# A ring of six row quarters, later routing steps, and sums and differences of half the row tiles from TensorE

## The edit

`yrec` becomes a ring of six quarters. For row tiles 6 to 11 of each batch, TensorE multiplies A's columns by the matrix twice, and B's columns by the matrix and by its negative, in products of 274 columns that add up to A+B and A-B in PSUM; ScalarE writes them straight to `yrec` and `logits` in three copies a tile. `combine` keeps tiles 0 to 5. The differences of the second stage of butterflies stay in `xin`, which is therefore released later. The remainder of the gate weights is taken one step later, `route`'s second and third part move one step later inside the butterflies, the squares are made earlier, and in half 1 ScalarE rounds the next batch's weight pieces behind the pairs 0 to 3 in place of 2 to 5. Not shown: the third matrix in `rowm`, filled once by VectorE as the negative of the second, and the constants of semaphores that follow from it.

```diff
--- before.py
+++ after.py
@@ -23,8 +23,9 @@
 R2 = 0.5 ** 0.5
 WCH = 512
 DEPTH = 4
-RING = 5
+RING = 6
 NORMS = ROWTILES + 1
+APART = 6
 NCOL = HALF + 1 + E
 
 
@@ -229,11 +230,11 @@
 
         with ExitStack() as sa:
             xin = [sb(f"xin{h}", [P, 3 * 8 * P], f32, sa) for h in range(2)]
-            wsum = sb("wsum", [P, 3 * 8 * P], f32, sa)
+            wsum = sb("wsum", [P, 3 * 4 * P], f32, sa)
             tsum = sb("tsum", [P, 12 * P], f32, sa)
             arena = sb("arena", [P, ARENA * P], f32, sa)
             vt = [sb(f"vt{h}", [P, VCOLS + 3], f32, sa) for h in range(2)]
-            rowm = sb("rowm", [P, 2, 2, NCOL], f32, sa)
+            rowm = sb("rowm", [P, 2, 3, NCOL], f32, sa)
             ab = sb("ab", [P, 2 * QUARTER // 2, 2, NCOL], f32, sa)
             ab_mid = sb("ab_mid", [1, NCOL], f32, sa)
             yrec = sb("yrec", [P, RING * QUARTER, REC], f32, sa)
@@ -326,7 +327,12 @@
 
             CONSTS = 16 * 3
             BF = 20
-            CB = 4 * 4 + 1
+            CB = 4 * 2 + 1
+            RB = APART + 3 * (ROWTILES - APART)
+
+            def copies(b, i):
+
+                return b * RB + (RB if i == -1 else i + 1 if i < APART else APART + 3 * (i + 1 - APART))
             RT = 21
 
             def home(b, s):
...
@@ -553,29 +559,28 @@
 
                     x8 = xin[h][:, :]
                     lo, hi = view(x8, 0, [(8 * P, 3), (1, 4 * P)]), view(x8, 4 * P, [(8 * P, 3), (1, 4 * P)])
-                    w8 = wsum[:, :]
-                    add(nc.vector.tensor_tensor(view(w8, 0, [(8 * P, 3), (1, 4 * P)]), lo, hi, ALU.add))
-                    last = nc.vector.tensor_tensor(view(w8, 4 * P, [(8 * P, 3), (1, 4 * P)]), lo, hi, ALU.subtract)
-                    last.then_inc(butterfly, 1)
+                    w4 = wsum[:, :]
+                    add(nc.vector.tensor_tensor(view(w4, 0, [(4 * P, 3), (1, 4 * P)]), lo, hi, ALU.add))
+                    add(nc.vector.tensor_tensor(hi, lo, hi, ALU.subtract))
+                    between(2)
                     dve.wait_ge(butterfly, prior + 6)
-                    dve.sem_inc(x_used[h], 1)
-                    between(2)
                     low_part(batch, 4 * h)
 
                     dve.wait_ge(planes_used[h], batch + 1)
                     ubase = (18 if h == 0 else 24) * P
                     a4 = arena[:, :]
                     add(nc.vector.tensor_tensor(view(tsum[:, :], 0, [(2 * P, 3), (1, 2 * P)]),
-                                                view(w8, 0, [(8 * P, 3), (1, 2 * P)]), view(w8, 2 * P, [(8 * P, 3), (1, 2 * P)]), ALU.add))
+                                                view(w4, 0, [(4 * P, 3), (1, 2 * P)]), view(w4, 2 * P, [(4 * P, 3), (1, 2 * P)]), ALU.add))
                     add(nc.vector.tensor_tensor(view(a4, ubase + 2 * P, [(6 * P, 3), (3 * P, 2), (1, P)]),
-                                                view(w8, 0, [(8 * P, 3), (P, 2), (1, P)]),
-                                                view(w8, 2 * P, [(8 * P, 3), (P, 2), (1, P)]), ALU.subtract))
-                    b_ = [view(w8, (4 + i) * P, [(8 * P, 3), (1, P)]) for i in range(4)]
+                                                view(w4, 0, [(4 * P, 3), (P, 2), (1, P)]),
+                                                view(w4, 2 * P, [(4 * P, 3), (P, 2), (1, P)]), ALU.subtract))
+                    b_ = [view(x8, (4 + i) * P, [(8 * P, 3), (1, P)]) for i in range(4)]
                     f, g = tsum[:, 6 * P:9 * P], tsum[:, 9 * P:12 * P]
                     f, g = (v.rearrange("p (k m) -> p k m", m=P) for v in (f, g))
                     add(nc.vector.tensor_tensor(f, b_[1], b_[3], ALU.subtract))
                     add(nc.vector.tensor_tensor(g, b_[1], b_[3], ALU.add))
                     low_part(batch, 4 * h + 1)
+                    between(3)
                     dve.wait_ge(butterfly, prior + 10)
                     c0, c1 = (view(tsum[:, :], i * P, [(2 * P, 3), (1, P)]) for i in range(2))
                     xb = (12 if h == 0 else 42) * P
@@ -586,6 +591,7 @@
                                                            ALU.mult, ALU.add))
                     low_part(batch, 4 * h + 2)
                     dve.wait_ge(butterfly, prior + 16)
+                    dve.sem_inc(x_used[h], 1)
                     ur = arena[:, (24 if h == 0 else 30) * P:][:, 0:6 * P]
                     ud = arena[:, (30 if h == 0 else 24) * P:][:, 0:6 * P]
                     for n, (part, sign) in enumerate(((0, 1), (0, -1), (3, 1), (3, -1))):
@@ -599,12 +605,12 @@
 
                     L = HALF + 1
                     pairs = logits[:, :, :].rearrange("p (i s) e -> p i s e", s=2)
-                    for k in range(4):
+                    for k in range(2):
                         before = 4 * b + k - RING
                         if before >= 0:
 
                             dve.wait_ge(scattered[before % 4], (before // 4 + 1) * (16 * QUARTER))
-                        dve.wait_ge(rows_evacuated, b * ROWTILES + 3 * k + 6)
+                        dve.wait_ge(rows_evacuated, copies(b, 3 * k + 2))
                         A, Bm = (view(ab[:, 3 * (k % 2), s, :], 0, [(2 * NCOL, 3), (1, 2), (1, HALF)]) for s in range(2))
                         la, lb = (ab[:, 3 * (k % 2):3 * (k % 2) + 3, s, L:NCOL] for s in range(2))
                         y = yrec[:, home(b, QUARTER * k), :]
@@ -615,8 +621,11 @@
 
                     dve.wait_ge(mid_row_evacuated, b + 2)
                     dve.wait_ge(combined, b * CB + CB - 1)
+                    dve.wait_ge(rows_evacuated, copies(b, -1))
                     nc.vector.tensor_copy(view(yrec[0:1, home(b, SLOTS - 1), :], 0, [(HALF, 2), (1, HALF)]),
                                           view(ab_mid[0:1, :], 0, [(1, 2), (1, HALF)])).then_inc(combined, 1)
+                def gate_residual(b):
+
                     dve.wait_ge(wg_high_done, b + 1)
                     nc.vector.tensor_tensor(wg_low[:], wg_bank, wg_high[:].bitcast(f32), ALU.subtract).then_inc(wg_low_done, 1)
 
...
@@ -697,10 +708,12 @@
                     butterflies(0, b + 1, b * (2 * BF) + 2 * BF)
                     combine(b)
                     route(b, 0)
-                    butterflies(1, b + 1, b * (2 * BF) + 3 * BF, lambda n: route(b, n))
+                    behind = {1: lambda: gate_residual(b), 2: lambda: route(b, 1), 3: lambda: route(b, 2)}
+                    butterflies(1, b + 1, b * (2 * BF) + 3 * BF, lambda n: behind[n]())
                 for b in range(B - 1):
                     finish(b)
                 combine(B - 1)
+                gate_residual(B - 1)
                 for part in range(3):
                     route(B - 1, part)
                 dve.wait_ge(slots_built, SLOT_STEPS)
...
@@ -791,12 +805,19 @@
                     pe.wait_ge(w2_evacuated, b * 4 + 4)
                     for i in range(ROWTILES):
                         bank = rbank[i % 3]
-                        pe.wait_ge(rows_evacuated, b * ROWTILES + i + 1)
+                        if i >= 3:
+                            pe.wait_ge(rows_evacuated, copies(b, i - 3))
                         for s in range(2):
                             for h in range(2):
                                 at = i * 2 * P + s * P
-                                last = nc.tensor.matmul(bank[:, s * NCOL:(s + 1) * NCOL], vt[h][:, at:at + P], rowm[:, h, s, :],
-                                                        start=(h == 0), stop=(h == 1))
+                                turned = vt[h][:, at:at + P]
+                                if i < APART:
+                                    last = nc.tensor.matmul(bank[:, s * NCOL:(s + 1) * NCOL], turned, rowm[:, h, s, :],
+                                                            start=(h == 0), stop=(h == 1))
+                                else:
+
+                                    signs = view(rowm[:, h, s, :], 0, [(s * NCOL, 2), (1, NCOL)])
+                                    last = nc.tensor.matmul(bank[:, 0:2 * NCOL], turned, signs, start=(s + h == 0), stop=(s + h == 2))
                         last.then_inc(rows_ready, 1)
                     pe.wait_ge(mid_v_evacuated, b * 2 + 3)
                     for h in range(2):
...
@@ -871,7 +892,12 @@
 
                     i = min(n, ROWTILES - 1)
                     slot = n + i
-                    act.wait_ge(combined, b * CB + (CB if i == ROWTILES - 1 else 4 * (i // 3) + 2))
+                    if i < APART:
+                        act.wait_ge(combined, b * CB + 4 * (i // 3) + 2)
+                    elif i < ROWTILES - 1:
+                        act.wait_ge(rows_evacuated, copies(b, i))
+                    else:
+                        act.wait_ge(combined, b * CB + CB)
                     act.wait_ge(squared, b * NORMS + n + 1)
                     nc.scalar.activation(squares[:, n % 2, :], yrec[:, home(b, slot), 0:DIM], ACT.Square,
                                          accum_out=sumsq[:, n:n + 1]).then_inc(squared, 1)
```

(55 more changed lines are left out.)

## The program it belongs to

```python
X = np.fft.fft(x, axis=1)            # x: (8, 3072, 256)
X = np.fft.fft(X, axis=2)
x = X.real.astype(np.float32).reshape(8 * 3072, 256)
# first mixture: routing on normalised rows
xn = x / (np.linalg.norm(x, axis=-1, keepdims=True) + 1e-06)
en = expert_emb / (np.linalg.norm(expert_emb, axis=-1, keepdims=True) + 1e-06)
logits = xn @ en.T / tau             # argmax -> expert, softmax -> gate
h = np.maximum(x[mask] @ w1[e], 0.0) # (256, 1024)
out[mask] = gate_w[mask, None] * (h @ w2[e])
# second mixture: the same with logits = x @ w_gate
```

## Where the time went without the edit

| | |
|---|---|
| device time, median of 3 | 2891.16 us (2888.84 to 2894.1) |
| profiled execution | 2890.57 us, span 2888.4 us |
| busy over the span | PE 2673.9 us (93%), DVE 1309.5 us (45%), ACT 1137.7 us (39%), POOL 642.6 us (22%) |
| busy in 215 to 258 us | PE 38.74, DVE 36.84, ACT 17.90, POOL 27.38 of 43.00 us; PEclk 0.84 |
| loads of weight pieces (`raw`), 150 to 440 us | 256.0 KB each, median 6.3 us from issue to landing |

### One profiled run, no edit

How to read it: one execution, slowest core, us unless ns; L and a number is a source line. 1 busy time by engine, 2 the same in 40 slices (tenths; PEclk the granted TensorE clock), 3 DMA queues, 4 the chain that set the end, 5 groups by cost and what they waited for, 6 DMA issues and landing times. The chain is left out here.

```text
span 2888.4 us, 63083 instructions
## 1 busy us (share of the span) xinstructions
PE 2673.9 (93%) x22938; PEld 2421.6 (84%) x22938; DVE 1309.5 (45%) x3916; ACT 1137.7 (39%) x2375; POOL 642.6 (22%) x639
## 2 busy tenths in 40 slices
PE   6867884599999999999999969999999999999998
PEld 5756774599999999999999958999999999999997
DVE  8888884244444544444444433323233333333232
ACT  3444452244444434434444323333333333334332
POOL 2455645111111111111111111111111111111111
PEclk9878886799999999999999989999999999999999
DMA  9567745337354545353635232254341523254220
GB/s 288 162 182 223 236 145 168 102 95 240 100 187 159 182 139 200 101 195 96 213 118 194 63 125 67 72 199 135 110 157 43 203 70 113 71 203 148 85 94 28
DMA packets 250197, 412.56 MB, mean 143 GB/s; under 512 B 41354, under 2 KB 192671, under 8 KB 236704
## 3 DMA queue, kind: packets, MB, share of 16 engines
q1 hardware_dynamic: 221568, 332.60, 36.3%
q0 software_dynamic: 28320, 75.94, 7.5%
HBM read 776.27 MB, written 133.29 MB: 315 GB/s over the span
## 5 line engine op out<-in xcount | busy, mean ns | idle before, releaser
L1161 DVE SCALAR_TENSOR_TENSOR m_hT_low<-m_hbank,m_hT_high 128x512 bf16<-128x512 f32 (+1 forms) x824 | 553.9, 673 | 1387.9 <-ACT m_hT_high L1274 1387.9
L1343 PE MATMUL m_hbank<-m_xT_low,up_high 128*128 128x256 bf16 (+1 forms) x3296 | 755.7, 272 | 0.0
L1345 PE MATMUL m_hbank<-m_xT_top,up_low 128*128 128x256 bf16 (+1 forms) x3296 | 746.0, 270 | 0.0
L1363 PE MATMUL m_ybank<-down_high,m_hT_low 128*128 128x264 bf16 (+1 forms) x3184 | 732.7, 278 | 0.0
L1365 PE MATMUL m_ybank<-down_low,m_hT_high 128*128 128x264 bf16 (+1 forms) x3184 | 728.8, 272 | 0.0
L1274 ACT ACTIVATE m_hT_high<-m_hbank 128x512 fp32r<-128x512 f32 (+1 forms) x824 | 480.5, 583 | 575.8 <-PE m_hbank L1345 575.5
L1340 PE MATMUL m_hbank<-m_xT_high,up_high 128*128 128x256 f32 (+1 forms) x3296 | 589.3, 301 | 6.0 <-DVE m_xT_low L1149 6.0
L1306 ACT ACTIVATE m_yr<-m_ybank,m_meta 128x264 f32<-128x264 f32 (+1 forms) x398 | 169.3, 475 | 779.8 <-PE m_ybank L1365 779.8
L1340 PEld LDWEIGHTS m_hbank<-m_xT_high,up_high 128*128 128x128 f32 x3296 | 443.6, 190 | 17.6 <-DVE m_xT_low L1149 7.2
L1360 PE MATMUL m_ybank<-down_high,m_hT_high 128*128 128x264 f32 (+1 forms) x3184 | 432.5, 288 | 1.0 <-issue 1.0
L1134 POOL DMA_INDIRECT records<-m_yr,m_idx x199 | 193.9, 974 | 1003.0 <-DVE m_idx L1219 915.4
(11 more groups left out here) (195 smaller groups left out, 2162.6 us busy)
## 6 DMA issues: line engine op xcount, KB each, us to landing
up_high<-w_high SPq DMA_DIRECT2D x210, 1024.0 KB, 6.3
down_high<-w_high SPq DMA_DIRECT2D x103, 1056.0 KB
up_low<-w_low SPq DMA_DIRECT2D x210, 512.0 KB, 7.1
down_high<-w_high SPq DMA_DIRECT2D x104, 1024.0 KB, 6.2
down_low<-w_low SPq DMA_DIRECT2D x103, 528.0 KB
down_low<-w_low SPq DMA_DIRECT2D x104, 512.0 KB, 7.3
m_xt<-records SPq DMA_DIRECT2D x192, 258.0 KB, 3.0
m_raw<-in_weights SPq DMA_DIRECT2D x66, 249.0 KB, 3.0
```

The lines of the kernel that those rows point to most:

```text
L1161: nc.vector.scalar_tensor_tensor(hT_low[:, j % 2, 2 * i:2 * i + 2, 0:w], hbank[i][:].rearrange("p (c t) -> p c t", c=2)[:, :, 0:w], 0.0, h ...
L1343: nc.tensor.matmul(h, top_half(up_high[:, j % 2, at:at + P]), xT_low[:, c, 0:w], start=False, stop=False, skip_group_check=True)
L1345: done = nc.tensor.matmul(h, up_low[:, j % 2, at:at + P], xT_top[:, c, 0:w], start=False, stop=(c == 1), skip_group_check=True)
L1363: nc.tensor.matmul(y, hT_low[:, j % 2, c, rows], top_half(down_high[:, j % 2, cols]), start=False, stop=False, skip_group_check=True)
```

## On the chip

The kernel now needs 1.2% more time.

| | before | after |
|---|---|---|
| device time, median of 4 | 2890.00 us (2887.44 to 2894.1) | 2926.23 us (2920.08 to 2926.38) |
| ratio to before | | 1.0118, 95% interval 1.0105 to 1.013 |
| span of the profiled execution | 2888.4 us | 2924.2 us |
| row tiles of batch 1 begin | 117.40 us | 118.39 us |
| row tiles of batch 7 begin | 459.66 us | 494.53 us |

The median of before now includes a fourth execution, taken together with the changed kernel's. The change costs 36.2 us. The row tiles of the last batch begin 34.9 us later, so nearly all of it lies in the periods of batches 1 to 6.

The account below looks back on a forecast made before the run. The prediction took one loop of VectorE and TensorE, no engine full, to set the first 540 us. A draw there, +24 us of load stalls and about 3.5 us in the last batch stood behind 2914 us, range 2886 to 2932.

Parts of the forecast that it names:

- a draw on the loop: In the VectorE and TensorE loop between second butterflies: longer products about +5 us, earlier norms and reordered butterflies about -5 us.
- 24 us of stall: Before the row tiles: ScalarE waits for late weight pieces, 3 to 4 us in each of seven batches, +24 us.
- 3.5 us in the last batch: At the end of the kernel: the last batch ends about 3.5 us later, for its longer row tiles.
- the issue time of the second piece: In SyncE's queue: next weight piece issued some 4 us after the butterflies' end, instead of 0.6 us before; lands 6.3 us later.
- +5 us for products of 274 columns: On TensorE in the loop: six row tiles grow from 0.93 to 1.84 us each, together about +5 us.
- -5 us for earlier norms and later routing: On the loop: norms about -1.9 us, 3.4 us of second-stage butterflies before their wait, some given back; about -5 us.
- VectorE's saving: On VectorE: 3.9 us of sums and differences and a 1.1 us scatter wait go, but VectorE waits in this loop anyway.
- The strongest way to the other side: Pieces land in time, longer tiles overlap waits, 3 of VectorE's 5 us show: about 2870 us; faster by over 0.2%: 0.18.

## Review

### Why the prediction was right

The forecast was 2914 us, within 2886 to 2932 us; the kernel took 2926.2 us against 2890.0 us before. The direction and its cause were right, and one term was too small. The forecast's own terms also do not add up to its number: a draw on the loop, 24 us of stall and 3.5 us in the last batch come to about 2918 us and not to 2914.

**The main cause.** The change releases `xin` about 2 us before the end of the second butterflies, where it was 12 us before, and has ScalarE round the next batch's weight pieces two pairs of columns earlier. SyncE's queue keeps program order, so it stands still for the release, issues x, and reaches the second piece only 3.1 us after the butterflies' end (231.35 against 228.24 us), where it had been 0.6 us ahead of it. The load lands about 6 us later, ScalarE stalls for it between two copies that TensorE needs, and the row tiles begin late. Putting the rounding back to its old place, one constant, brought the changed kernel from 2926.2 to 2890.9 us; handling the pieces ahead of x in the queue brought it to 2889.9 us. The two edits together in the old kernel, with nothing else, cost 29.6 us (2918.6 against 2889.0), while either alone cost nothing (2892.6 against 2892.4, and 2889.9 against 2889.0).

**How the order of the queue was read.** The forecast took the issue time of the second piece from the release, the 4.35 us for x and the two stores before it, and put it 4 us after the butterflies' end. It was 3.1 us in the period shown. By the Trainium skill, page "DMA: Bandwidth & Descriptors", section "Anatomy of one DMA — SWDGE (gpsimd) path", a semaphore wait is served by the sequencer that issues, before dispatch, and the transfer engines themselves do not wait. The section is about transfers that GpSimd issues; for SyncE's queue the trace agrees on the first half: nothing is issued on it for 5.2 us (220.7 to 225.9 us), although the store of a finished piece stands right behind the loads of x. Whether the transfer engines wait no run here shows.

**The stall, and the term that was too small.** The forecast put 3 to 4 us of stall in front of the row tiles in seven batches, 24 us. The delay was of that size: the way from the butterflies' end to the first row tile grew by 3.7 us in the period shown and by 1.5 to 5.2 us in batches 1 to 6, 3.4 in the mean and 20 us together. Batch 0 and batch 7 show no stall, so there were six and not seven. What was left out is TensorE's clock behind the idle time. Behind stalls of 2.6 to 4.7 us the granted clock was 0.64 to 0.78 over the six short tiles, where it was 1.00 in the kernel with the rounding put back, and they took 8.0 us in the mean in place of 5.9: about 2.2 us in each of six batches, 13 us. What was off is thus the size of the loads' term: 24 us, where curing the wait returned 35.3 and 36.3 us (37.7 and 38.7 us when each time is taken against the kernel before on its chip); 20 us of delay and 13 us of slow tiles make most of it. The Trainium skill, page "TensorE: Matmul & The Clock Gate", section "HAM oscillation — how this bites in real kernels", describes bursts of products that restart at the lower clock behind each wait for a transfer. The runs agree for all six stalls of the changed kernel, with the granted clocks above; in the period shown the first tiles come 1.82 us apart behind the stall and the later ones 0.93 us apart. They do not agree everywhere: a stall of 3.54 us in another kernel had no slow tiles behind it (see the last section).

**The draw on the rest of the loop.** The forecast was +5 us for products of 274 columns and -5 us for earlier norms and later routing. With the waits for pieces cured in either way the changed kernel took as long as the old one (ratios 1.000 and 0.9993), so the draw held. Both halves are real and large. The later routing alone took the old kernel to 2864.8 us, 27.6 us below it. With the pieces first in the queue, putting all twelve tiles in short products took the changed kernel from 2.5 us below the old one to 32.0 us below it (2889.9 and 2856.9 us). In the period shown, the norms' step moved by -1.8 us (forecast -1.9), the rest behind it by -3.1 us, and the six long tiles took 11.25 us where six short ones take 5.9.

**VectorE's saving.** The forecast said that the 3.9 us of sums and differences taken off VectorE a batch are worth nothing, since it waits in this loop anyway. The trace agrees: VectorE instead waited up to 9.5 us for the last row tiles (47.4 us in five waits from 86 to 440 us). No run took this work off VectorE without making TensorE's products longer, so its worth by itself is not shown. The strongest way to the other side, 2870 us by short waits and VectorE's saving showing, did not come about with any variant that kept six long tiles.

**The last batch.** Forecast: 3.5 us longer. From the start of its row tiles to the last step of its routing it took 29.6 us against 27.1 us, so 2.5 us longer.

### What to carry to other kernels

Before work moves from a busy engine to another, find the loop that sets the period and price the work on it: here VectorE had the higher load (294 of 344 us from 86 to 430 us, TensorE 265) but waited 5 us a period, and TensorE's longer products lay on the loop. A queue that issues in program order makes each wait in it a wait for all that stands behind it, so put a transfer that is needed only later behind those that are needed at once. And an idle stretch in front of TensorE can cost more than its length, as the work behind it may run at the lower clock: here 2.2 us in the mean behind each of six stalls of 2.6 to 4.7 us.

### What the runs showed of the hardware

The length of an idle stretch did not decide by itself what clock came behind it. In the changed kernel 2.6 us of it (179.9 to 182.5 us) had 7.3 us at a granted clock of 0.78 behind them. In the kernel before with only the later release of `xin`, twelve short tiles took 13.14 us (granted clock 0.87) behind a stall of 1.83 us. In the kernel before with the later release and the earlier rounding together they took 11.48 us (granted clock 1.00) behind one of 3.54 us:

```profile
180.79 11.48 PE L797 MATMUL rbank<-rowm,vt 128*128 128x137 f32 x96 [3.54 <-ACT vt L896]
```

What else decides was not tested.

Two small changes, the later release that holds up the queue and ScalarE's earlier rounding, each free by itself (ratios 1.0003 and 1.0002), gave a ratio of 1.0104 together. What remains open is what the ring of six is worth. The kernel before with the later routing alone lies 27.6 us below the kernel before, the changed kernel with short products and the pieces first 32.0 us below; the two differ in the ring and in more than that.
